# Seven slots of 120 rows in place of eight of 96, and another order of the first stores and loads

## The chip, the cores and the metric

One core of one Trainium2 chip runs the kernel. The metric is the device time of one execution in microseconds, the median of several runs; less is better. One execution was also profiled, and all rows below come from it.

## What is computed

```python
X = np.fft.fft(np.fft.fft(x, axis=1), axis=2).real     # x: 4 x 3008 x 256
t = X.reshape(12032, 256)
h = t @ w_in                                            # 256 x 2048
out = (h * (1.0 / (1.0 + np.exp(-h)))) @ w_out          # 2048 x 256
```

All in fp32. The tables of cosines and sines are made on the host, as is the reordering of `x`.

## The kernel before

The length 3008 is 47 x 64. The transform along it is a 47-point part (`dft47`, a product with a table over 24 folded residues times `GROUPS` = 4 groups of points, so 96 rows, and 24 more rows for the middle point in slot 0) and a 64-point part (`dft64_tile`, L442). A batch of `x` comes in 8 `SLOTS` of 8 points each per row; each slot is loaded (`load_x`, L203), summed (`sum_x`, L338), folded into even and odd (`even_odd_x`, L345) and, in the loop, folded again (`corner_x`, L365). The result of `dft47` is copied out of PSUM, stored to `a_scr` in DRAM and read back in another order (`load_a`, L227) for `dft64_tile`. The transform over the 256 columns is folded into the first weight matrix (`transform_weights`, L497), which gives the even and odd matrices `e`, `o`; the column that doesn't fit goes by `mid_row`, `w_mid`, `e_mid` for the weights and `um`, `mid_rows`, `u_mid` for the data (`dft47_mid`, `dft64_mid`, L509 to L533). All operands of the two layers are split into a high and a low part in fp32r, so each product is three (`split_product`, L453).

A batch is 3 tiles of up to 512 columns, a tile 16 units (one per 128 of the 2048 hidden features). A unit is `layer1` (6 products) on TensorE, `make_h` on DVE (three operations), two SiLU activations on ACT (`silu`, L602), the low part `g_lo` on POOL (`split_g`, L355) and `layer2` (12 products), three units later (`LAG` = 3). PSUM is two halves of a ring (two banks each) and four banks `acc`; who fills a half waits for `freed`, who reads it for `filled`. `schedule` (L63) writes out by hand at which unit the jobs for the next tile or batch stand: `dft64_tile` as "even"/"odd", and four `dft47_part` jobs, per part of slots and kind, after units 18, 19, 30 and 31. In the loop `sum_x`, `even_odd_x` and `corner_x` for the next batch run on POOL.

All transfers are issued by SP in program order on one queue. The start, which the change reorders, is in program order:

- SP (L272 to L305): `x` slot 0, table `dft47`, slots 1 to 7, `fold`, `xm`, `mid47`, then `win` quarters and the stores of `a_first` in turns, `load_a(0, 0)`, `w_mid`, `e_mid`, the first part of `um`, `wout` first half, `u_mid` 0, `wout` second half, the rest of `um`, `u_mid` 1 and 2, `load_a(0, 1)`.
- TensorE (L536 to L560): `dft47_first` for 8 slots (8 products of 128 columns each), four odd weight transforms, `dft47_mid`, even 0, `dft64_mid` for tile 0, even 1, the first tile's `dft64_tile`, `dft64_mid` for tiles 1 and 2, then three `layer1` with even 2 and 3 between them.
- ACT (L643 to L670) and DVE (L737 to L761) copy, round and split what these leave; in the first batch DVE does the folding, and TensorE the last fold, by accumulating two products.

## Time and profile before

| | us |
|---|---|
| median of 3 runs | 868.13 |
| lowest, highest | 867.22, 868.56 |
| the profiled execution, its own time | 867.98 |
| its span | 866.2 |
| TensorE busy | 854.1 |
| POOL, ACT, DVE busy | 558.1, 435.4, 435.1 |

The span runs from the first to the last record of the profile. Its 40 slices of 21.7 us show TensorE full from the second slice to the last but one, and the 16 engines that carry transfers full in the first slice (9 tenths), about half in the next two, and little used later. A record is one instruction; an fp32 product shows as two records, an fp32r product as one. "granted clock" is TensorE's, as a share of full speed. A wait is put down to the event that came last.

### The profile page before, as it was taken

How to read it: one execution, taken by the hardware profiler on the slowest of the kernel's cores; microseconds unless marked ns; L12 is line 12 of the kernel's file. 1: busy time of each engine (PE TensorE's matmuls, PEld its weight loads, DVE VectorE, ACT ScalarE, POOL GpSimd, SP SyncE). 2: the span in 40 equal slices, each digit the busy share in tenths (PEclk: the TensorE clock that was granted, in tenths of full speed). 3: DMA queues.
4: the chain of work that ended last, by engine and by line, in shares of the span. 5: the costliest groups of instructions: out<-in, count | busy, mean ns of one | idle time of the engine just before them, and what ended most of it. 6: DMA issues, size and time to landing. Idle time of an engine off the chain costs nothing.

```text
span 866.2 us, 11289 instructions
## 1 busy us (share of the span) xinstructions
PE 854.1 (99%) x3912; PEld 704.5 (81%) x3912; DVE 435.1 (50%) x660; ACT 435.4 (50%) x474; POOL 558.1 (64%) x321
## 2 busy tenths in 40 slices
PE   6999999999999999999999999999999999999998
PEld 6578878778888888878888887877888888888886
DVE  5375445455555455445545554545545545455552
ACT  2474554554554554555545446455455445545543
POOL 1169978845566996956555897875555555566563
PEclk9999999999999999999999999999999999999999
DMA  9651120030015103012005212003000101000101
GB/s 272 209 143 55 37 89 6 1 121 25 1 51 131 37 19 93 1 50 73 25 0 140 61 37 81 14 0 121 26 1 26 60 0 45 2 1 11 39 1 49
DMA packets 27410, 46.66 MB, mean 54 GB/s; under 512 B 4900, under 2 KB 15880, under 8 KB 27364
## 3 DMA queue, kind: packets, MB, share of 16 engines
q1 hardware_dynamic: 27365, 46.01, 17.7%
q8 instruction: 34, 0.56, 0.3%
q14 instruction: 11, 0.09, 0.0%
HBM read 27.34 MB, written 18.66 MB: 53 GB/s over the span
## 4 chain that ended last, share of the span: by engine, by line
PE 96%; DVE 2%; issue 1%; DMA 0%; ACT 0%; DVEq 0%; ACTq 0%
PE acc L485 20%; PE acc L491 20%; PE acc L487 20%; PE ring L454 10%; PE ring L455 10%; PE ring L456 10%; PE ring L416 2%; PE ring L449 2%; PE acc L505 1%; PE ring L431 1%; PE ring L432 1%; DMA xin<-x_dev 0%; PE ring L531 0%; DVE wo_lo L693 0%; DVE base L708 0%
## 5 line engine op out<-in xcount | busy, mean ns | idle before, releaser
L360 POOL TENSOR_TENSOR g_lo<-g,g_hi 128x1024 fp32r<-128x1024 f32 (+1 forms) x192 | 454.4, 2367 | 271.9 <-ACT g_hi L610 271.8
L608 ACT ACTIVATE g<-h 128x1024 f32<-128x1024 f32 (+1 forms) x192 | 200.5, 1044 | 384.9 <-DVE h L713 384.7
L708 DVE SCALAR_TENSOR_TENSOR base<-u_mid,e_mid,ring 128x512 f32<-128x512 f32 (+1 forms) x192 | 141.3, 736 | 321.2 <-PE ring L456 321.2
L491 PE MATMUL acc<-g_lo,wo_hi 128*128 128x512 f32 (+1 forms) x768 | 297.2, 387 | 0.0
L485 PE MATMUL acc<-g_hi,wo_hi 128*128 128x512 f32 (+1 forms) x768 | 297.1, 387 | 0.0
L487 PE MATMUL acc<-g_hi,wo_lo 128*128 128x512 f32 (+1 forms) x768 | 297.0, 387 | 0.0
L610 ACT ACTIVATE g_hi<-h 128x1024 fp32r<-128x1024 f32 (+1 forms) x192 | 197.1, 1027 | 0.0
L491 PEld LDWEIGHTS acc<-g_lo,wo_hi 128*128 128x128 f32 x768 | 144.5, 188 | 28.2
L485 PEld LDWEIGHTS acc<-g_hi,wo_hi 128*128 128x128 f32 x768 | 144.7, 188 | 27.8
L487 PEld LDWEIGHTS acc<-g_hi,wo_lo 128*128 128x128 f32 x768 | 144.3, 188 | 27.8
L712 DVE TENSOR_TENSOR h<-base,ring 128x512 f32<-128x512 f32 (+1 forms) x192 | 130.0, 677 | 19.4
L713 DVE TENSOR_TENSOR h<-base,ring 128x512 f32<-128x512 f32 (+1 forms) x192 | 128.5, 670 | 0.0
L454 PE MATMUL ring<-uv_hi,e_hi 128*128 128x512 f32 (+1 forms) x192 | 82.2, 428 | 1.0 <-DVE h L713 0.8
L456 PE MATMUL ring<-uv_lo,e_hi 128*128 128x512 f32 (+1 forms) x192 | 74.4, 388 | 0.0
L455 PE MATMUL ring<-uv_hi,e_lo 128*128 128x512 f32 (+1 forms) x192 | 74.4, 387 | 0.0
L454 PE MATMUL ring<-uv_hi,o_hi 128*128 128x512 f32 (+1 forms) x192 | 74.3, 387 | 0.0
L455 PE MATMUL ring<-uv_hi,o_lo 128*128 128x512 f32 (+1 forms) x192 | 74.3, 387 | 0.0
L456 PE MATMUL ring<-uv_lo,o_hi 128*128 128x512 f32 (+1 forms) x192 | 74.3, 387 | 0.0
L454 PEld LDWEIGHTS ring<-uv_hi,e_hi 128*128 128x128 f32 x192 | 36.2, 189 | 11.3 <-issue 3.9
L693 DVE TENSOR_TENSOR uv_lo<-ring,uv_hi 128x512 fp32r<-128x512 f32 (+1 forms) x24 | 16.3, 681 | 57.1 <-ACT uv_hi L599 57.1
L455 PEld LDWEIGHTS ring<-uv_hi,e_lo 128*128 128x128 f32 x192 | 36.2, 189 | 8.8 <-issue 3.4
L454 PEld LDWEIGHTS ring<-uv_hi,o_hi 128*128 128x128 f32 x192 | 36.2, 189 | 7.1
(50 smaller groups left out, 471.8 us busy)
## 6 DMA issues: line engine op xcount, KB each, us to landing
xin<-x_dev SPq DMA_DIRECT2D x28, 384.0 KB, 5.0
out_t<-out_sb SPq DMA_DIRECT2D x32, 256.0 KB, 2.2
a_in<-a_scr SPq DMA_DIRECT2D x48, 128.0 KB, 2.3
a_scr<-a_out SPq DMA_DIRECT2D x12, 384.0 KB, 3.0
out_t<-out_sb SPq DMA_DIRECT2D x16, 241.0 KB, 3.6
win<-w_in SPq DMA_DIRECT2D x4, 512.0 KB, 5.9
wout<-w_out SPq DMA_DIRECT2D x2, 1024.0 KB, 6.9
u_mid<-mid_rows SPq DMA_DIRECT2D x8, 256.0 KB, 3.9
```

The source lines that it names most:

```text
L360: nc.gpsimd.tensor_tensor(g_lo[r % LAG][:, :, 0:WIDTH[j]], g[:, r % 2, :, 0:WIDTH[j]], g_hi[r % LAG][:, :, 0:WIDTH[j]].bitcast(f32), ALU.s ...
L454: nc.tensor.matmul(dst, w_hi, v_hi, start=start, stop=False)
L455: nc.tensor.matmul(dst, w_lo, v_hi, start=False, stop=False)
L456: return nc.tensor.matmul(dst, w_hi, v_lo, start=False, stop=stop)
L485: nc.tensor.matmul(acc[:, a, 0:WIDTH[j]], wo_hi[:, f, w], g_hi[r % LAG][:, s, 0:WIDTH[j]], start=f == 0, stop=False)
L487: nc.tensor.matmul(acc[:, a, 0:WIDTH[j]], wo_lo[:, f, w], g_hi[r % LAG][:, s, 0:WIDTH[j]], start=False, stop=False)
L491: last = nc.tensor.matmul(acc[:, a, 0:WIDTH[j]], wo_hi[:, f, w], g_lo[r % LAG][:, s, 0:WIDTH[j]], start=False, stop=f == FB - 1)
L608: nc.scalar.activation(g[:, r % 2, :, 0:WIDTH[j]], h[:, r % 2, :, 0:WIDTH[j]], ACT.Silu)
L610: nc.scalar.activation(g_hi[r % LAG][:, :, 0:WIDTH[j]], h[:, r % 2, :, 0:WIDTH[j]], ACT.Silu).then_inc(g_hi_ready, 1)
L708: nc.vector.scalar_tensor_tensor(base[:, r % 2, w], u_mid[j][:, :], e_mid[:, f:f + 1], ring[:, half, 0, w], ALU.mult, ALU.add).then_inc(ba ...
L712: nc.vector.tensor_tensor(h[:, r % 2, 0, w], base[:, r % 2, w], ring[:, half, 1, w], ALU.add)
L713: nc.vector.tensor_tensor(h[:, r % 2, 1, w], base[:, r % 2, w], ring[:, half, 1, w], ALU.subtract).then_inc(freed[half], 1)
```

## The change

`GROUPS, SLOTS` become 5 and 7: a slot has 120 rows (24 x 5), the 35 points include the middle one, and points beyond 32 are zeros. A slot is loaded as 128 rows, of which 8 are zeros, in two halves of 2 KB per row. `dft47` has a table of its own for the last part. In the first stage slots 0 to 3 are as before (DVE folds twice, TensorE by two products), slots 4 and 5 together and slot 6 alone are folded fully by DVE (`corner_x`) and need four products each. `xeo` has four buffers instead of two. In the loop the two parts are 4 and 3 slots, with jobs after units 18, 19, 28 and 29.

`dft64_mid` is one product for all batches, with a second product with a unit matrix that turns it (`turn_mid`); `um` is stored once. The two memsets of `o_hi` and `o_lo` row 0 and that of `xin` are gone, the table `fold` holds what they stood for. SP stores rows 0 to 39 of `a_first` (the first tile's) in two pieces, issues the first half of `wout`, `load_a(0, 0)`, `um`, then the other 80 rows, `u_mid` 0, `w_mid`, `e_mid`, and the second half of `wout`. TensorE does the last slot after `dft47_mid`, and five weight transforms ahead of the first tile. ACT and DVE round and split the first half of `wout` around that tile. DVE waits for all stores of `a_first` before its first `make_h`.

The diff, cut to its core:

```diff
-GROUPS, SLOTS = 4, 8
-ROWS1 = K1 * GROUPS
-ROWS0 = ROWS1 + K1
+GROUPS, SLOTS = 5, 7
+ROWS = K1 * GROUPS
+N2_ROWS = GROUPS * SLOTS
+FIRST_ROWS = 2 * PAIRS * GROUPS
 XBUF = 4
+PARTS = [(0, 4), (4, SLOTS)]
+FIRST_GROUPS = [(0, 1), (1, 2), (2, 3), (3, 4), (4, 6), (6, 7)]
+FOLDED_BY_PE = 4
+WEIGHTS = [(odd, q) for odd in (1, 0) for q in range(4)]
...
-DFT47_AFTER = [18, 19, 30, 31]
+DFT47_AFTER = [18, 19, 28, 29]
...
-AM_SLOT, UM_FIRST_SLOT, UV_SLOT, UM_SLOT = SLOTS, SLOTS + 1, SLOTS + 2, SLOTS + 4
-FIRST_SLOT = SLOTS + 5
+GROUP_SLOT = [0, 1, 2, 3, 4, 6]
+AM_SLOT, UT_SLOT, UM_SLOT, UV_SLOT = 5, 7, 8, 9
+FIRST_SLOT = 11
...
+                elif not isinstance(b, int):
+                    sp.wait_ge(xs_ready, b * SLOTS)
+                sp.dma_start(xin[:, c % XBUF].rearrange("p (h s) o d -> p h (s o d)", h=2),
+                             x[b, c].rearrange("h p n -> p h n")).then_inc(x_loaded[c % XBUF], 16)
...
+            def store_a_first(rows, first, end):
+                half, _, read, _ = ring_slot(GROUP_SLOT[[group[1] for group in FIRST_GROUPS].index(end)])
                 sp.wait_ge(freed[half], read)
                 for kind in range(2):
                     dst = a_scr[0, kind].rearrange("k (g i) d -> (k g) i d", g=GROUPS)
-                    sp.dma_start(dst[:, c:c + 2, :], a_first[:, kind, c:c + 2, :]).then_inc(a_stored[kind], 16)
+                    sp.dma_start(dst[rows, first:end, :],
+                                 a_first[rows, kind, first:end, :]).then_inc(a_stored[kind], 16)
...
+            def store_um():
+                half, _, read, _ = ring_slot(UM_SLOT)
                 sp.wait_ge(freed[half], read)
-                sp.dma_start(mid_rows[:, w], um[:, w]).then_inc(um_stored, 16)
+                sp.dma_start(mid_rows.rearrange("b m n -> (b m) n"), um[:, :]).then_inc(um_stored, 16)
+            def store_w_mid():
+                sp.wait_ge(mid_row_ready, 4)
+                sp.dma_start(w_mid.rearrange("(a n) -> a n", a=1),
+                             mid_row[:, :, :].rearrange("a q n -> a (q n)")).then_inc(mid_row_stored, 16)
+            def load_e_mid():
+                sp.wait_ge(mid_row_stored, 16)
+                sp.dma_start(e_mid[:, :], w_mid.rearrange("(f p) -> p f", p=P),
+                             allow_slow_non_contiguous=True).then_inc(e_mid_loaded, 16)
...
-            sp.dma_start(dft47[:, :, :], dft47_t).then_inc(dft47_loaded, 16)
+            sp.dma_start(dft47[:, 0:4, :], dft47_t[:, 0:4, :]).then_inc(dft47_loaded, 16)
             for c in range(1, SLOTS):
                 load_x(0, c)
-            sp.dma_start(fold[:, :, :, :], fold_t).then_inc(fold_loaded, 16)
             sp.dma_start(xm[:, :, :, :], x_mid).then_inc(xm_loaded, 16)
             sp.dma_start(mid47[:, :, :, :], mid47_t).then_inc(mid47_loaded, 16)
+            sp.dma_start(dft47[:, 4:6, :], dft47_t[:, 4:6, :]).then_inc(dft47_end_loaded, 16)
+            sp.dma_start(fold[:, :, :, :], fold_t).then_inc(fold_loaded, 16)
             load_win(0)
-            store_a_first(0)
             sp.dma_start(dft64[:, :, :], dft64_t).then_inc(dft64_loaded, 16)
+            sp.dma_start(ident[:, :], ident_t).then_inc(ident_loaded, 16)
             load_win(1)
-            store_a_first(2)
+            store_a_first(slice(0, FIRST_ROWS), 0, 4)
             load_win(2)
-            store_a_first(4)
+            store_a_first(slice(0, FIRST_ROWS), 4, SLOTS)
             load_win(3)
-            store_a_first(6)
-            load_a(0, 0)
-            sp.wait_ge(mid_row_ready, 4)
-            sp.dma_start(w_mid.rearrange("(a n) -> a n", a=1),
-                         mid_row[:, :, :].rearrange("a q n -> a (q n)")).then_inc(mid_row_stored, 16)
-            sp.wait_ge(mid_row_stored, 16)
-            sp.dma_start(e_mid[:, :], w_mid.rearrange("(f p) -> p f", p=P),
-                         allow_slow_non_contiguous=True).then_inc(e_mid_loaded, 16)
-            store_um(UM_FIRST_SLOT, slice(0, WIDTH[0]))
             load_wout(0)
+            load_a(0, 0, stored=32)
+            store_um()
+            store_a_first(slice(FIRST_ROWS, ROWS), 0, SLOTS)
             sp.wait_ge(um_stored, 16)
             load_mid(0, 0)
+            store_w_mid()
+            load_e_mid()
             load_wout(1)
-            store_um(UM_SLOT, slice(WIDTH[0], COLS))
-            sp.wait_ge(um_stored, 32)
             load_mid(0, 1)
             load_mid(0, 2)
-            load_a(0, 1, ring_slot(UV_SLOT + 1))
+            load_a(0, 1, ring_slot(UV_SLOT + 1), 48)
...
+        def even_odd_x(eng, ops, b, c, n=1):
+            eng.wait_ge(xs_ready, b * SLOTS + c + n)
+            at, to = slice(c % 2, c % 2 + n), slice(c % 4, c % 4 + n)
+            ops.tensor_tensor(xeo[:, to, 0], xs[:, at, 0:2], xs[:, at, 2:4], ALU.add)
+            ops.tensor_tensor(xeo[:, to, 1], xs[:, at, 0:2], xs[:, at, 2:4], ALU.subtract).then_inc(xeo_ready, n)
+        def corner_x(eng, ops, b, c, n=1):
+            eng.wait_ge(xeo_ready, b * SLOTS + c + n)
+            lo, hi = (xeo[:, c % 4:c % 4 + n, :, i, :].rearrange("p i s d -> p s i d") for i in range(2))
+            ops.tensor_tensor(xc[:, 0:2, c:c + n], lo, hi, ALU.add)
+            ops.tensor_tensor(xc[:, 2:4, c:c + n], lo, hi, ALU.subtract).then_inc(xc_ready, n)
...
-            nc.gpsimd.memset(xin[ROWS1:ROWS0, 1:XBUF], 0.0).then_inc(x_zeroed, 1)
             pool.wait_ge(xm_loaded, 16)
             nc.gpsimd.tensor_tensor(xm_eo[:, 0], xm[:, 0], xm[:, 1], ALU.add)
             nc.gpsimd.tensor_tensor(xm_eo[:, 1], xm[:, 0], xm[:, 1], ALU.subtract).then_inc(xm_folded, 1)
-            pool.wait_ge(eo_lo_ready, 4)
-            nc.gpsimd.memset(o_hi[0:1, :].bitcast(f32), 0.0).then_inc(o_row_zero, 1)
-            nc.gpsimd.memset(o_lo[0:1, :].bitcast(f32), 0.0).then_inc(o_row_zero, 1)
...
+                first, end = PARTS[part]
                 pe.wait_ge(freed[half], used)
-                pe.wait_ge(xc_ready, (b - 1) * SLOTS + part * (SLOTS // 2) + SLOTS // 2)
+                pe.wait_ge(xc_ready, b * SLOTS + end)
                 for s in range(2):
-                    at = kind * 2 + s
-                    last = nc.tensor.matmul(ring[0:ROWS1, half, s, :], dft47[0:n, at],
-                                            xc[part][0:n, at].rearrange("p i d -> p (i d)"),
+                    last = nc.tensor.matmul(ring[0:ROWS, half, s, 0:(end - first) * P], dft47_table(kind, s, part),
...
+            def dft47_first(i):
+                half, used, _, _ = ring_slot(GROUP_SLOT[i])
+                first, end = FIRST_GROUPS[i]
+                n = (end - first) * P
+                if GROUP_SLOT[i] >= 2:
                     pe.wait_ge(freed[half], used)
+                pe.wait_ge(xeo_ready if i < FOLDED_BY_PE else xc_ready, end)
                 for kind in range(2):
                     for s in range(2):
-                        at = kind * 2 + s
-                        dst = ring[0:ROWS1, half, 0, at * P:at * P + P]
-                        nc.tensor.matmul(dst, dft47[0:n, at], xeo[0:n, c % 2, s, 0], start=True, stop=False)
-                        last = nc.tensor.matmul(dst, dft47[0:n, at + 2 * kind], xeo[0:n, c % 2, s, 1],
-                                                start=False, stop=True)
+                        dst = ring[0:ROWS, half, kind, s * n:s * n + n]
+                        table = dft47_table(kind, s, int(first >= PARTS[1][0]))
+                        if i < FOLDED_BY_PE:
+                            nc.tensor.matmul(dst, table, xeo[:, first:end, s, 0], start=True, stop=False)
+                            last = nc.tensor.matmul(dst, dft47[0:ROWS, 2 + s] if kind else table, xeo[:, first:end, s, 1],
+                                                    start=False, stop=True)
+                        else:
+                            last = nc.tensor.matmul(dst, table,
+                                                    xc[:, kind * 2 + s, first:end].rearrange("p i d -> p (i d)"),
+                                                    start=True, stop=True)
...
+            def dft64_mid():
+                half, used, _, _ = ring_slot(UT_SLOT)
+                am_half, _, am_read, _ = ring_slot(AM_SLOT)
+                pe.wait_ge(dft64_loaded, 16)
                 pe.wait_ge(freed[half], used)
-                for bank, j in enumerate(tiles):
-                    for i in range(PAIRS):
-                        at, n = pair_columns(j, i)
-                        last = nc.tensor.matmul(ring[0:BATCH, half, bank, at:at + n], am[:, :, j * PAIRS + i],
-                                                dft64[:, 0, P - n:P], start=True, stop=True)
-                last.then_inc(filled, 1)
+                pe.wait_ge(freed[am_half], am_read)
+                nc.tensor.matmul(ring[:, half, 0, 0:BATCH * K1 // 2], dft64[:, 0, :],
+                                 am[:, :, :].rearrange("p b k -> p (b k)"), start=True, stop=True).then_inc(filled, 1)
+            def turn_mid():
+                half, used, _, _ = ring_slot(UM_SLOT)
+                ut_half, _, ut_read, _ = ring_slot(UT_SLOT)
+                pe.wait_ge(ident_loaded, 16)
+                pe.wait_ge(freed[half], used)
+                pe.wait_ge(freed[ut_half], ut_read)
+                nc.tensor.matmul(ring[0:BATCH * K1 // 2, half, 0, 0:P], ut[:, :], ident[:, :],
+                                 start=True, stop=True).then_inc(filled, 1)
...
+            for i in range(FOLDED_BY_PE):
+                dft47_first(i)
+            pe.wait_ge(dft47_end_loaded, 16)
+            dft47_first(4)
+            dft47_mid(AM_SLOT)
+            dft47_first(5)
             pe.wait_ge(fold_loaded, 16)
-            transform_weights(1, range(4))
-            dft47_mid(AM_SLOT)
-            transform_weights(0, [0])
-            pe.wait_ge(dft64_loaded, 16)
-            half, _, read, _ = ring_slot(AM_SLOT)
-            pe.wait_ge(freed[half], read)
-            dft64_mid(UM_FIRST_SLOT, [0])
-            transform_weights(0, [1])
+            transform_weights(0)
+            dft64_mid()
+            transform_weights(1)
+            turn_mid()
+            transform_weights(2)
+            transform_weights(3)
+            transform_weights(4)
             for parity in range(2):
                 half, used, _, _ = ring_slot(UV_SLOT + parity)
                 dft64_tile(0, parity, half, used, 0)
-            dft64_mid(UM_SLOT, range(1, TILES))
-            pe.wait_ge(o_row_zero, 2)
-            pe.wait_ge(eo_lo_ready, 4 + 1)
+            transform_weights(5)
+            pe.wait_ge(eo_lo_ready, 5)
             for r in range(LAG):
                 half, used, _, _ = ring_slot(FIRST_SLOT + r)
                 layer1(0, r, half, used, ring_slot(UV_SLOT + 1))
                 if r < 2:
-                    transform_weights(0, [2 + r])
+                    transform_weights(6 + r)
...
+            def copy_a_first(i):
+                half, _, _, fill = ring_slot(GROUP_SLOT[i])
+                first, end = FIRST_GROUPS[i]
                 act.wait_ge(filled, fill)
-                nc.scalar.activation(a_first[:, :, c, :],
-                                     ring[0:ROWS1, half, 0].rearrange("p (k n) -> p k n", k=2),
-                                     ACT.Copy).then_inc(freed[half], 1)
+                for kind in range(2):
+                    last = nc.scalar.activation(
+                        a_first[:, kind, first:end].rearrange("p i (s d) -> p s i d", s=2),
+                        ring[0:ROWS, half, kind, 0:(end - first) * DIM].rearrange("p (s i d) -> p s i d", s=2, d=P),
+                        ACT.Copy)
+                last.then_inc(freed[half], 1)
...
+            for i in range(5):
+                copy_a_first(i)
+            copy_mid(am[:, :, :].rearrange("p b k -> p (b k)"), AM_SLOT)
+            copy_a_first(5)
+            round_eo(0)
+            copy_mid(ut[:, :], UT_SLOT)
+            round_eo(1)
+            copy_mid(um[:, :], UM_SLOT)
+            round_eo(2)
+            round_eo(3)
+            round_wo(0)
+            round_eo(4)
             for parity in range(2):
                 half, _, _, fill = ring_slot(UV_SLOT + parity)
                 round_uv(0, parity, half, fill)
+            round_wo(1)
+            round_eo(5)
             for r in range(LAG):
+                half, _, read, _ = ring_slot(FIRST_SLOT + r)
                 if r < 2:
+                    round_eo(6 + r)
+                if r > 0:
+                    round_wo(1 + r)
...
+            for i, (first, end) in enumerate(FIRST_GROUPS):
+                for c in range(first, end):
+                    if c >= 2:
+                        dve.wait_ge(xeo_ready, c - 1)
+                    sum_x(dve, nc.vector, 0, c)
+                if i >= 4:
+                    dve.wait_ge(filled, GROUP_SLOT[end - 5] + 1)
+                even_odd_x(dve, nc.vector, 0, first, end - first)
+                if i >= FOLDED_BY_PE:
+                    corner_x(dve, nc.vector, 0, first, end - first)
+                else:
+                    dve.nop().then_inc(xc_ready, end - first)
+            for t in range(4):
+                split_eo(t)
+            split_wo(0)
+            split_eo(4)
             for parity in range(2):
                 split_uv(0, 0, parity, (UV_SLOT + parity) % 2, 0)
+            split_wo(1)
+            split_eo(5)
 
             dve.nop().then_inc(acc_read_dve, 2)
             for a in range(2, 4):
                 dve.nop().then_inc(out_stored[a], 16)
+            for kind in range(2):
+                dve.wait_ge(a_stored[kind], 48)
             dve.wait_ge(e_mid_loaded, 16)
             for r in range(LAG):
                 make_h(0, r, (FIRST_SLOT + r) % 2, FIRST_SLOT + r + 1)
                 if r < 2:
+                    split_eo(6 + r)
+                if r > 0:
+                    split_wo(1 + r)
```

## Rows read from the trace of the kernel before

**Rows 1.** The page's first part: busy time, share of the span, instructions.

```profile
PE 854.1 (99%) x3912; PEld 704.5 (81%) x3912; DVE 435.1 (50%) x660; ACT 435.4 (50%) x474; POOL 558.1 (64%) x321
```

**Rows 2.** Table by stretch: from:to, length, busy per engine, PEclk (granted clock), DMA share, GB/s.

```profile
5.00:10.00 5.00, 3.47 (x16) 3.50 (x17) 3.41 (x7) 0.20 (x1) 0.00 (x0) 1.00 1.04 270
...
65.00:800.00 735.00, 735.00 (x3312) 609.30 (x3311) 370.36 (x560) 374.70 (x400) 502.71 (x292) 1.00 0.14 42
```

**Rows 3.** Chain of waits, first 66 us: start us, us, engine, tile, line, records.

```profile
0.76 4.12 DMA xin<-x_dev
...
6.53 0.71 PE ring L431 x2
...
32.88 0.92 PE ring L531 x8
...
35.71 0.91 PE ring L449 x8
...
63.23 0.49 PE ring L454
```

**Rows 4.** Timeline of TensorE: start us, us, line, operands, records, idle before them.

```profile
7.04 0.64 PE L432 MATMUL ring<-xeo,dft 120*96 120x128 f32 x2
7.46 0.63 PE L431 MATMUL ring<-xeo,dft 120*96 120x128 f32 x2
...
12.85 0.38 PE L432 MATMUL ring<-xeo,dft 120*96 120x128 f32 x2
13.07 0.38 PE L431 MATMUL ring<-xeo,dft 120*96 120x128 f32 x2
...
23.12 7.03 PE L505 MATMUL acc<-win,fold 128*128 128x512 f32 x16
...
37.96 1.91 PE L531 MATMUL ring<-dft,am 128*4 128x128 f32 x16 [0.46 <-DVE uv_lo L693]
...
58.03 0.49 PE L454 MATMUL ring<-uv_hi,e_hi 128*128 128x482 f32 x1 [0.82 <-DVE h L713]
```

**Rows 5.** Chain over the whole span, one `dft47_part`; and the records of L416.

```profile
115.12 1.72 PE ring L416 x4
...
L416 PE MATMUL ring<-xc,dft x48: 590/592/596, 115.0 to 588.9; 120*96 120x512 f32 x24, 96*96 96x512 f32 x24
```

**Rows 6.** Timeline of DVE, the first folds and the first `make_h`.

```profile
4.90 0.69 DVE L342 TENSOR_TENSOR xs<-xin 120x512 f32<-120x512 f32 x1 [4.90 <-DMA xin<-x_dev]
5.63 0.43 DVE L349 TENSOR_TENSOR xeo<-xs 120x256 f32<-120x256 f32 x1
...
41.50 0.72 DVE L708 SCALAR_TENSOR_TENSOR base<-u_mid,e_mid,ring 128x482 f32<-128x482 f32 x1 [2.71 <-PE ring L456]
42.25 0.66 DVE L712 TENSOR_TENSOR h<-base,ring 128x482 f32<-128x482 f32 x1
...
44.39 1.21 DVE L693 TENSOR_TENSOR wo_lo<-wout,wo_hi 128x1024 fp32r<-128x1024 f32 x1
```

**Rows 7.** Transfers of two stretches: 5 to 10 us, then 17.3 to 17.9 us.

```profile
DMA packets 382, 1.35 MB, mean 270 GB/s; under 512 B 52, under 2 KB 52, under 8 KB 382
...
DMA packets 134, 0.25 MB, mean 410 GB/s; under 512 B 14, under 2 KB 14, under 8 KB 134
```

**Rows 8.** Issues of transfers: count, KB each, us to landing (`wout`: its second half).

```profile
a_scr<-a_out SPq DMA_DIRECT2D x12, 384.0 KB, 3.0
...
e_mid<-w_mid SPq DMA_DIRECT2D x1, 8.0 KB, 2.8
...
wout<-w_out SPq DMA_DIRECT2D x1, 1024.0 KB, 8.4
```

**Rows 9.** Timeline of SP's queue: start us, us of issuing, line, transfer.

```profile
36.22 0.43 SPq L255 DMA_DIRECT2D wout<-w_out  x1
41.00 0.28 SPq L250 DMA_DIRECT2D mid_rows<-um  x1
44.75 0.81 SPq L245 DMA_DIRECT2D u_mid<-mid_rows  x2
```

259 lines of the change are left out of this document (101 added, 158 removed).

## The prediction

> **What bounds the kernel now.** I read four views in this order: busy shares, the table by stretch, the chain of waits, and then each engine's timeline from 0 to 75 us. TensorE is busy 99% of the span [rows 1], and from 65 to 800 us it is busy 735.00 of 735.00 us [rows 2]. So in the loop only TensorE work counts: what is taken from DVE, ACT, POOL or the queue there is worth nothing, what is taken from TensorE is worth its whole length. The chain [rows 3] says the same of most of the start: first load, DVE's folding, then TensorE without a break from 6.53 to 37.5 us. From 41.5 to about 63 us the chain runs through DVE (`make_h`, `split_eo`, `split_wo`), with a few short gaps on TensorE. The change can therefore gain (a) TensorE work in the loop, (b) TensorE work ahead of the first tile, (c) the DVE-led stretch after it; and (c) begins when `e_mid`, `mid` and the first `layer1` product are all there.
>
> **Loop, the sure part.** Each of three passes has four `dft47_part` jobs, each of two fp32 products of 512 columns (four records), 1.72 us [rows 5]. With slots 4 to 6 in the second part, two of the four jobs have 384 columns. The contraction and output rows (120 where there were 96 or 120) don't set a product's length: 96-row and 120-row forms both stand at 592 ns in the trace's grouping, and the row here shows one of them [rows 5]. Gain 2 x 1.72 x 0.25 x 3 = 2.6 us. The moved jobs (28, 29 for 30, 31) are covered: the sums of slot 6 come on POOL after unit 24, ahead of the `g_lo` that TensorE waits for anyway. Bounds 2.5 to 2.6: a record of 128 columns takes 0.109 us [rows 4], one of 512 takes 0.43, so hardly any of it is fixed.
>
> **First stage, TensorE.** Eight slots of eight products of 128 columns. In the first 5.2 us of work two records are 0.43 us apart, later 0.22 [rows 4], while the granted clock in the table by stretch stays at 1.00 [rows 2]; 128 fp32 columns in 0.218 us are the level of 2.4 GHz, 0.43 that of 1.2 GHz. At the higher level the stage is 64 x 0.218 = 14.0 us. Afterwards it is four slots of eight, 7.0 us, one group of four products of 256 columns, 1.74, and one of four of 128, 0.87: 9.6 us. Gain 4.4 us. Then `dft64_mid`: 0.92 and 1.91 us [rows 3, 4] become one product of 48 columns and one of 128, together about 0.3. Gain 2.5 us.
>
> **First stage, what feeds it.** A slot is now 128 x 4 KB = 512 KB (480 or 384 before), moved as runs of 2 KB where it was 4 KB. Over 5 to 10 us the engines were full [rows 2] and moved 270 GB/s, in 330 packets of 4 KB (1.35 MB in 382, of which 52 are tiny); over 17.3 to 17.9 us, on `win` with two 2 KB runs per partition (0.25 MB in 134), 410 GB/s [rows 7]. The new load has just that form, so I take 2 KB in 0.087 us per engine: 1.4 us a slot instead of 1.5 to 2.0. The other end, 270 GB/s, is 1.95 us a slot; that is rival B. By the nearer row the first slot lands at about 4.3 us instead of 4.88 [rows 3] and TensorE starts 0.6 us earlier; slots 1 to 6 land at about 6.4, 7.8, 9.2, 10.5, 11.9 and 13.3. DVE: a sum 0.69, each half of a fold 0.43 [rows 6]; the group of slots 4 and 5 adds two sums, two folds and two corner sums of 512 elements, each about 0.69, and ends near 15.4 us, when TensorE ends slot 3 (5.95 + 5.2 at the low level + the rest at the high one = 15.5). So the four corner operations on DVE are hidden, with next to no slack: 0 to 0.5 us lost. ACT now has two copies per group; slot 6 needs the half that the copy of slots 4 and 5 frees (1.1 us), of which `dft47_mid` hides 0.8. Its group ends near 19.5 us, where the eight slots ended at 23.1 [rows 4].
>
> *A rule against it.* The trace moved 270 GB/s in 4 KB runs and 410 in 2 KB runs [rows 7]. The Trainium skill (DMA: Bandwidth & Descriptors, "Why small descriptors are slow") says that every packet costs a small fixed number of cycles besides its bytes, and finds packetizing worth it only for very small runs. By that rule halving the run gains nothing, the slots stay at some 1.95 us, and the time would be rival B's.
>
> **To the first tile.** `win` 0 and 1 are there in time. `win` 2 is queued behind the first store (four slots, 40 rows), lands near 21.5, needed at 23.3. `win` 3 is queued on SP behind the wait for slot 6's copy (20.4), lands near 25; needed at 25.0. Then comes the point I think is late: SP issues `load_wout(0)` (1 MB) ahead of `load_a(0, 0)`. The transfers of this queue come out in order: the 16 KB `mid_rows` store issued at 41.00 behind `wout` released SP only at 44.7, when that 1 MB, issued at 36.22 with 8.4 us to landing, was in [rows 8, 9]. So `a_in` lands near 29.8, while TensorE, after five `transform_weights` of 1.75 us, is ready at 28.6: 1.2 us of new stall (0 to 2). The first tile starts at about 29.9 instead of 35.7 [rows 3]. The 80 remaining rows (1,120 KB) are stored behind it and hurt only what follows.
>
> **e_mid and the DVE stretch.** SP's order is now: `um`'s store, the 80 rows, wait for `um`, `u_mid` 0, `w_mid`, wait, `e_mid`, then the second half of `wout`. The 80 rows in runs of 7 KB are not in the trace. From the loop's stores of 384 KB (3.0 us to landing, [rows 8]) less some 2 us for issue and landing they take about 2.8 us, by the 270 GB/s of 4 KB loads 4.3. The queue is free of them at 31.5 to 33, `w_mid` has landed at 33.6 to 35, and `e_mid` takes 2.8 us from issue to landing [rows 8]: 36.5 to 38. I take 37.3. DVE's new wait for 48 on `a_stored` (its `base` and `h` lie where `a_first` lay) is over by 34; queued behind it is only `make_h`. The first `layer1` ends near 34.1. So DVE's first `base` is at 37.3 instead of 41.50 [rows 6], a gain of 4.2 us, and what is late next is no longer TensorE but this short chain of transfers. Between that `base` and the first product after the second tile at 63.23 [rows 3] DVE had 21.7 us; now `split_wo(0)` and `(1)` are done before it, beside the tile. That takes two operations of 1.2 us and a contended third one's surplus [rows 6], 3.2 us, and 18.5 are left (walked through unit by unit: `h` 1.9 us each, `split_eo` 0.6, two `split_wo`, ACT's two activations 2.0 each and POOL's 2.3 behind them, which end before TensorE asks). Second half of `wout`: landed near 40, asked for at 41. Gain of start: 4.2 + 3.2 = 7.4 us.
>
> **Sum.** The span 866.2 loses 7.4 + 2.6 = 10.0 us. The profiled execution's own time is 867.98, 1.8 us above its span, and 0.15 below the median of 868.13. 867.98 - 10.0 = **858.0 us**. The check from the other side: TensorE's own limit. 4.4 + 2.5 + 0.6 + some 1.9 us of gaps (0.46 of them at 37.96 [rows 4]) + 2.6 = 12.0, so nothing below 856.0 can come out. The four corner operations, the extra products' wait, `ident` and the padded rows of tables are in the above; the dropped memsets of POOL at 32 to 35.5 us and of `xin` were beside other work: nothing.
>
> **Rivals.** *A, forecast:* first tile at 30, `base` at 36.5 to 39; 856.8 to 860.2. *B, loads in halves are no faster than whole ones:* slot 4, 5 and 6 land at 13.6, 15.6 and 17.6; slots 4 and 5 are folded at 19.1, slot 6 done on TensorE at 23.1, as now. The tile slides to 33.6, `base` to 41.7, so only the 3.2 of DVE's stretch, some 0 of the start and 2.6 of the loop are left: 862.2. For it: 4 KB loads hold 270 GB/s from 5 us on; against it: `win` [rows 7]. *C, TensorE's limit:* stores and transfers quick enough that `base` never waits: 856.0 to 856.8. *D, slower:* TensorE waits for DVE's folds, for `win` 3, for `a_in` and for `h`, four gaps within 25 us, just after it reached the higher level. If it fell back to 1.2 GHz at the first of them (15.5 us) and stayed there until the DVE stretch ends, some 19 us of its work would double, of which 4 fall into waits: +15, 873. It decides from 14 us of work at the low level on; below that the 10.0 us cover it. Against it: after gaps of 0.46 and 0.82 us at 37.96 and 58.03 the products that follow are as short as before [rows 4]. The Trainium skill (TensorE: Matmul & The Clock Gate, Part 1) states that the throttled state is the default and that activity releases it, which is the mechanism of D. *E, nothing to measure:* delays of the start eat the first stage's gain and the DVE stretch stays, 866 to 869.
>
> **Chances.** A 0.62, B 0.22, C 0.08, D 0.04, E 0.04. Range 856.0 to 863.0: C to B, with what their bounds add. About 0.2% (1.7 us) is what a measurement of this kernel tells from no change. Faster: A, B, C and a part of E, 0.93; the rest of E, 0.03, within; slower D, 0.04.
>
> **What would show it.** Right: two L416-like jobs per pass at 1.29 us; slot 1's load landed by 6.6 us; slot 6's group done near 19.5; the first tile waiting for `a_in` rather than for TensorE; DVE's first `base` near 37 with `e_mid` as what ended its wait; the first product after the second tile near 55.8. B shows itself in slot 4's landing after 13 us; D in 128-column records 0.43 us apart after 12 us; C in a first `base` that waited for TensorE. I am wrong if the queue takes transfers out of order, or if the 7 KB stores take much longer than 4 us.

## The result, and the profile after

The changed kernel takes 862.62 us (median of 8 runs, 861.15 to 865.15), the kernel before 867.81 (8 runs beside it). The ratio is 0.9944, 95% interval 0.993 to 0.9958: faster, by 0.6%, but by 5.2 us where 10.0 were forecast. The time lies inside the forecast range, 0.4 us below its upper end, and the gain is about half of the predicted one.

The profiled execution of the changed kernel took 864.01 us, with a span of 862.1 us. Its busy shares:

```profile
PE 847.0 (98%) x3844; PEld 700.7 (81%) x3844; DVE 436.8 (51%) x659; ACT 432.5 (50%) x477; POOL 539.9 (63%) x303
```

TensorE is busy 7.1 us less than in [rows 1] (854.1), although some of its work now runs at a lower clock, and the span is 4.1 us shorter. Table by stretch (stretch, its length, busy us and instruction counts of PE, PEld, DVE, ACT and POOL, granted clock, DMA share, GB/s), to be read against [rows 2]:

```profile
5.00:10.00 5.00, 4.33 (x20) 4.30 (x21) 2.83 (x7) 0.56 (x2) 0.00 (x0) 1.00 1.01 348
...
20.00:27.50 7.50, 6.68 (x24) 3.00 (x22) 1.38 (x2) 3.87 (x10) 0.00 (x0) 1.00 0.67 200
27.50:35.00 7.50, 4.18 (x12) 1.92 (x13) 1.85 (x3) 2.84 (x5) 0.00 (x0) 1.00 0.99 315
35.00:37.50 2.50, 2.50 (x15) 2.50 (x14) 2.02 (x3) 0.57 (x1) 0.00 (x0) 0.53 0.48 140
37.50:40.00 2.50, 2.50 (x7) 1.23 (x7) 1.42 (x2) 1.60 (x3) 0.00 (x0) 0.79 0.13 9
...
65.00:800.00 735.00, 735.00 (x3322) 612.05 (x3321) 373.27 (x564) 375.05 (x400) 492.19 (x278) 1.00 0.14 45
```

Three things are new. TensorE idles for 3.3 of the 7.5 us from 27.5 on. It then runs 2.5 us at a mean granted clock of 0.53, close to the lower of its two levels, and 2.5 more at 0.79. The DMA engines, full behind it (0.99), are busy only 0.67 of the time from 20 to 27.5 us. TensorE's timeline (start us, us busy, line, operation; in brackets the idle time just before and what ended it) says where it waited:

```profile
16.44 1.96 PE L447 MATMUL ring<-xc,dft 120*120 120x256 f32 x8 [0.77 <-DMA dft<-dft_t]
...
19.57 1.13 PE L447 MATMUL ring<-xc,dft 120*120 120x128 f32 x8 [0.36 <-ACT a_first L611]
...
22.26 0.32 PE L546 MATMUL ring<-am,dft 128*128 128x48 f32 x2
...
24.30 0.42 PE L556 MATMUL ring<-ident,ut 128*48 128x128 f32 x2
...
27.45 3.70 PE L520 MATMUL acc<-win,fold 128*128 128x512 f32 x8 [0.82 <-DMA win<-w_in]
34.46 3.19 PE L465 MATMUL ring<-dft,a_in 128*128 128x98 f32 x16 [3.32 <-DMA a_in<-a_scr]
37.44 2.44 PE L520 MATMUL acc<-win,fold 128*128 128x512 f32 x4
```

The first tile starts at 34.46, after 3.32 us of waiting for `a_in`, not at 29.9, and takes 3.19 us where it took 1.95 in the kernel before. TensorE was ready for it at 31.14, where 28.6 was forecast. SyncE's queue shows why (us of issuing, not of transfer; [rows 9] before):

```profile
21.43 0.66 SPq L226 DMA_DIRECT2D a_scr<-a_first  x2
22.14 0.40 SPq L290 DMA_DIRECT2D win<-w_in  x1
22.58 0.84 SPq L275 DMA_DIRECT2D wout<-w_out  x1
24.59 3.48 SPq L248 DMA_DIRECT2D a_in<-a_scr  x4
28.11 0.43 SPq L260 DMA_DIRECT2D mid_rows<-um  x1
28.58 0.89 SPq L226 DMA_DIRECT2D a_scr<-a_first  x2
34.64 0.36 SPq L255 DMA_DIRECT2D u_mid<-mid_rows  x1
35.05 0.29 SPq L264 DMA_DIRECT2D w_mid<-mid_row  x1
38.39 0.38 SPq L269 DMA_DIRECT2D e_mid<-w_mid  x1
38.81 1.21 SPq L275 DMA_DIRECT2D wout<-w_out  x1
```

`a_in`'s four transfers took 3.48 us to issue behind `win` and `wout`, and landed 6.4 us after that. `um`, behind them, took 6.5 us to land and held SyncE until 34.64; `w_mid` and `e_mid` then took 3.3 and 2.9 us one after the other. DVE's timeline, against [rows 6]:

```profile
7.62 0.69 DVE L357 TENSOR_TENSOR xs<-xin 120x512 f32<-120x512 f32 x1 [2.10 <-DMA xin<-x_dev]
...
41.49 0.72 DVE L737 SCALAR_TENSOR_TENSOR base<-u_mid,e_mid,ring 128x482 f32<-128x482 f32 x1 [0.26 <-DMA e_mid<-w_mid]
...
47.57 1.27 DVE L722 TENSOR_TENSOR wo_lo<-wout,wo_hi 128x1024 fp32r<-128x1024 f32 x1 [0.26 <-ACT wo_hi L661]
48.77 0.70 DVE L737 SCALAR_TENSOR_TENSOR base<-u_mid,e_mid,ring 128x482 f32<-128x482 f32 x1
...
50.64 2.13 DVE L722 TENSOR_TENSOR wo_lo<-wout,wo_hi 128x1024 fp32r<-128x1024 f32 x1
...
54.68 0.71 DVE L737 SCALAR_TENSOR_TENSOR base<-u_mid,e_mid,ring 128x482 f32<-128x482 f32 x1
```

The first `base` stands at 41.49, where it stood before (41.50). So the whole gain ahead of it was used up in waits and in TensorE's lower clock, and what is left is some of the DVE stretch and the loop. The chain of waits (start, us, what) says which waits came last between 27 and 48 us:

```profile
27.48 6.94 DMA a_in<-a_scr
34.46 3.19 PE ring L465 x16
37.65 2.23 PE acc L520 x4
...
46.49 1.06 ACT wo_hi L661
```

It goes from `a_in` through the tile, the transforms and the first products to ACT's third rounding of `w_out`, and from there to the third `base` (48.77). `w_mid`, `e_mid` and the first `base` are not on it, but they are close to it: from the first `base` to the third DVE has only two noted gaps, 0.38 and 0.26 us. The same chain shows the DVE stretch's end and the loop's products, against [rows 3, 5]:

```profile
61.99 0.49 PE ring L470
...
113.88 1.72 PE ring L425 x4
...
159.97 1.29 PE ring L425 x4
```

63.23 before against 61.99 is 1.24 us; four jobs of 1.72 became two of 1.72 and two of 1.29, three times, 2.58 us; together 3.8 of the span's 4.1.

A milestone makes the experiments easy to read. In 16 of 18 profiles of the changed kernel and its variants, span less the start of DVE's fifth `base` is 807.2 to 807.5 us (862.1 less 54.68 here; runs 12 and 13 have 808.2 and 808.0). It is 810.3 before, 2.9 more, of which the loop is 2.6. So nearly every difference between these profiles is made ahead of the fifth `base`. From the first `base` to the fifth it was 14.42 us before (41.50 to 55.92), and is 12.5 to 13.2 in all of the variants. What remains is when the first `base` starts.

Runs of the changed kernel spread more than those of before (861.15 to 865.15 against 866.99 to 868.56), and the spread goes with the mean granted clock: three runs at 1.0 took 861.15 to 861.56, four at 0.998 took 862.61 to 864.01, the one at 0.996 took 865.15.

### The profile page after: what moved, and what is told of

It reads as the page before. It is cut to its first block, busy times and chain, and to the rows that moved or that the text cites. A ratio compares the mean times of both kernels' runs of the same rounds, so it can differ in the third digit from the quotient of the medians.

```text
span 862.1 us, 11124 instructions
## 1 busy us (share of the span) xinstructions
PE 847.0 (98%) x3844; PEld 700.7 (81%) x3844; DVE 436.8 (51%) x659; ACT 432.5 (50%) x477; POOL 539.9 (63%) x303
## 4 chain that ended last, share of the span: by engine, by line
PE 94%; DMA 2%; DVE 1%; issue 1%; ACT 1%; SPq 1%; DVEq 0%; ACTq 0%
PE acc L501 20%; PE acc L507 20%; PE acc L503 20%; PE ring L470 10%; PE ring L471 10%; PE ring L472 10%; PE ring L465 2%; PE ring L425 2%; DMA a_in<-a_scr 1%; DMA xin<-x_dev 1%; PE acc L520 1%; DMA dft<-dft_t 1%; PE ring L447 0%; SPq L248 0%; DMA a_scr<-a_first 0%
```

## The experiments

Theory Q: SyncE's queue between 20 and 38 us (its order, the backlog of `wout`) holds `a_in` and `e_mid`, and with them the first `base`. Rivals: W, TensorE's clock falls after the waits that the change makes, and that costs the rest; S, the new form of the `x` loads gave little or much; T, TensorE's and ACT's own work after the tile holds `base`, whatever the queue does. All medians stand beside the kernel before in the same comparison (867.4 to 868.2 us). The letters inside each expectation are its own, and there is no run 14.

**1. `a_in` ahead of `wout`.** The parts of `w_out` are rounded and split after the tile, so that they don't wait in front of it.

```diff
             load_win(3)
-            load_wout(0)
             load_a(0, 0, stored=32)
+            load_wout(0)
```

> The changed kernel with load_a(0, 0) issued ahead of the first half of w_out instead of behind it; so that ACT and DVE don't stand at a w_out that is not there, their first two parts of w_out are rounded after the first tile. Theory Q (order of the queue: the 1 MB ahead is what makes a_in land at 34.4 us): a_in lands before 31 us, the first tile starts at about 31.1, right behind the weight transforms, with no 3.3 us wait and no fall of the clock (the tile's 16 records take 1.9 us, not 3.2). DVE's first base stays near 41, since um, the 80 rows and e_mid have the same bytes ahead of them; the time is 0.5 to 2 us under the changed kernel's. Theory I (issuing and engines are slow in 20 to 28 us, whatever the order): a_in lands after 32.5, the tile starts later than 32.5 and the time is within 0.5 us of the changed kernel's.

Median 863.01 us (860.73 to 864.01), ratio 0.995 [0.9937, 0.9962]; the profiled run has a span of 858.9 at clock 1.0. Its queue and its first `base`:

```profile
24.44 1.76 SPq L248 DMA_DIRECT2D a_in<-a_scr  x4
26.25 0.43 SPq L275 DMA_DIRECT2D wout<-w_out  x1
...
39.16 0.72 DVE L737 SCALAR_TENSOR_TENSOR base<-u_mid,e_mid,ring 128x482 f32<-128x482 f32 x1 [1.08 <-DMA e_mid<-w_mid]
```

The tile starts at 30.44 with no wait: Q is right on `a_in`. `base` is 2.3 us earlier in this profile. Yet the median did not move. The profiled execution is the fastest of the five (860.73), and the other four have a clock of 0.996 to 0.998. In the profile TensorE waits later instead, for `h`; that such waits are what lowers the clock in the other four is likely, but no trace of them shows it.

**2. One transform more ahead of the tile**, to fill the wait for `a_in`.

```diff
             transform_weights(4)
+            transform_weights(5)
             for parity in range(2):
                 ...
-            transform_weights(5)
```

> The changed kernel with the sixth weight transform (1.7 us of TensorE work) put ahead of the first tile, into the wait for a_in. Theory K (the 3.3 us wait itself lets TensorE fall to the 1.2 GHz level, and that costs part of the difference between runs of 859 and of 863 us): the wait shrinks to 1.6 us, the tile's 16 records take about 1.9 us instead of 3.2, the granted clock is 1.00 from 35 to 40 us, and the time is 1 to 2.5 us lower. Theory E (only the arrival of e_mid at 41.3 us sets what follows, the clock's fall lies in its shadow): first layer1 ends earlier, DVE's first base stays at 41.5, and the time is within 0.5 us of the changed kernel's.

861.97 us (860.91 to 862.8), 0.9933 [0.992, 0.9946]. All five timed runs are at clock 1.0. The wait for `a_in` was cut to 1.66 us and the tile takes 2.05:

```profile
34.56 2.05 PE L465 MATMUL ring<-dft,a_in 128*128 128x98 f32 x16 [1.66 <-DMA a_in<-a_scr]
```

The tile starts no earlier, and the fall of the clock is gone. `base` stands at 40.65, 0.84 earlier, but that is not the clock's doing: it waited for `e_mid`, issued 0.88 earlier because `w_mid`'s store took 2.4 us here and 3.3 there. The median's 0.65 us is inside what the intervals leave open, so the price of the clock's fall is not measured; that the runs at a lowered clock are gone is.

**3. 48 rows ahead in place of 40** (`FIRST_ROWS = 48`).

> The changed kernel with 48 rows of a_first stored ahead and 72 behind, instead of 40 and 80 (40 rows divide over 10 of the 16 engines, 48 over all). Theory U (the stores of 40 rows load a part of the engines, and everything queued on these comes late: engines 43 to 76 per cent busy from 20 to 27.5 us): win's last quarter lands by 26.4 instead of 27.4, SP is released for load_a by 23.8 instead of 24.6, a_in and e_mid come about 1 us earlier, time 0.5 to 1.5 us lower. Theory I (SP's issuing and the arrival time of slot 6 set these times): no landing moves by more than 0.3 us, time within 0.5 us; the 72 rows on 12 engines may even cost up to 0.6 us of e_mid.

862.45 us (861.48 to 863.59), 0.9946 [0.9933, 0.9959]: no difference. SyncE issued `a_in` at 24.74, against 24.59: the number of rows stored ahead is not what holds the issue. In this profile, of the fastest execution, the tile started at 33.58 all the same.

**4 to 6. The form of the `x` loads.** Rows of 4 KB in place of two runs of 2 KB (4), 120 rows in place of 128 (5), 96 rows of 4 KB with the rest zeroed, which leaves a fifth of the points out of the computation (6).

```diff
-                sp.dma_start(xin[:, c % XBUF].rearrange("p (h s) o d -> p h (s o d)", h=2),
-                             x[b, c].rearrange("h p n -> p h n")).then_inc(x_loaded[c % XBUF], 16)
+                sp.dma_start(xin[0:ROWS, c % XBUF].rearrange("p (h s) o d -> p h (s o d)", h=2),
+                             x[b, c].rearrange("h p n -> p h n")[0:ROWS]).then_inc(x_loaded[c % XBUF], 16)
```

(the edit of run 5)

> The changed kernel with each slot of x loaded as rows of 4 KB instead of two halves of 2 KB; the same bytes. Theory R (2 KB runs move 340 to 400 GB/s, 4 KB runs 270): 5 to 10 us shows 270 GB/s, slot 1 lands at about 8 us, slots 5 and 6 at 16 and 18 us; slot 6's group ends some 2.5 to 3.5 us later, and the time rises by 2 to 3 us. Theory S (the size of a run makes no difference, the 348 GB/s of the changed kernel are due to 128 rows on 16 engines): landings within 0.3 us of the changed kernel's, the same time within 0.5 us.

> The changed kernel with the 120 used rows of each slot loaded, without the 8 rows of zeros. Theory W (how rows fall on the 16 engines sets the rate: 128 rows give each engine 8, the kernel before had 96 and 270 GB/s): 120 rows leave an engine without work or the split uneven, the rate over 5 to 10 us falls from 348 to 330 GB/s or less, slot 6 lands at most 1 us later; time within 0.7 us of the changed kernel's, as DVE's folds hide most of it. Theory V (the rate belongs to the new layout of x in DRAM, not to the number of rows): the rate stays at 348, the slots land 0.1 us earlier each.

> One look at the rate of loading alone: rows of 4 KB as in the kernel before, but only 96 of the 128 rows of each slot, the others held at zero, so a fifth of the points is left out of the computation. Theory W (96 rows, six to an engine, load at 270 GB/s; 128 rows of the same 4 KB at 370): over 5 to 10 us 260 to 285 GB/s, slot 1 lands 1.9 us after slot 0's table or later. Theory V (96 rows were slow before for another reason, as where the rows lay in DRAM): 340 GB/s or more.

Median 863.09 us (860.42 to 866.82), 0.9949 [0.9929, 0.9969] for run 4; 867.56 (865.72 to 870.49), 0.9999 [0.9987, 1.0011] for run 5; 861.31, one run, for run 6. The transfers from 5 to 10 us, first the changed kernel, then each of the three:

```profile
DMA packets 904, 1.74 MB, mean 348 GB/s; under 512 B 55, under 2 KB 55, under 8 KB 904
```

```profile
DMA packets 509, 1.85 MB, mean 370 GB/s; under 512 B 57, under 2 KB 57, under 8 KB 509
```

```profile
DMA packets 599, 1.17 MB, mean 233 GB/s; under 512 B 30, under 2 KB 30, under 8 KB 599
```

```profile
DMA packets 403, 1.40 MB, mean 280 GB/s; under 512 B 61, under 2 KB 61, under 8 KB 403
```

Pieces of 2 KB and of 4 KB move at nearly the same rate; the number of rows makes the difference: 128 rows 348 and 370 GB/s, 96 rows 280 (270 before, [rows 7]), 120 rows 233. The eight zero rows that the change loads are worth 5 us (867.56 against 862.62): without them the change brings nothing. Run 5 also shows the clock's part:

```profile
20.26 3.74 PE L447 MATMUL ring<-xc,dft 120*120 120x256 f32 x8 [3.79 <-DVE xc L372]
```

After a wait of 3.79 us the eight products take 3.74 us, not 1.96, and the table by stretch has the clock at 0.50 from 20 to 25 us. For 120 rows the Trainium skill (DMA: Bandwidth & Descriptors, "Why a DMA increments its semaphore by 16 and not by 1") states how a transfer is spread: over the largest number of engines up to 16 that divides its slowest dimension, so 15 for 120 rows and 16 for 128 or 96. By that rule 96 rows use as many engines as 128, yet run 6 has 280 GB/s and run 4 has 370; and with 15 engines in place of 16, 348 would become 326 (an estimate from that page's rule and the 348 of the trace), not 233. So the number of engines alone does not explain the rates, and their cause stays open.

**7. Window 3 ahead of the second store**, behind whose wait it was queued.

```diff
             load_win(2)
-            store_a_first(slice(0, FIRST_ROWS), 4, SLOTS)
             load_win(3)
+            store_a_first(slice(0, FIRST_ROWS), 4, SLOTS)
             load_wout(0)
```

> The changed kernel with the last quarter of w_in issued ahead of the second store of the first tile's rows. It takes away the wait of SP for slot 6 (21.4 us) in front of that quarter. Theory N: the quarter lands by 24 us, the fourth weight transform doesn't wait (0.8 us before), but a_in (34.4) and e_mid (41.3) have the same transfers ahead of them and come less than 1 us earlier, so that the wait ahead of the first tile grows by what the transform gains; time within 1 us. Theory M (the late quarter is what the start waits for): first tile and e_mid 1.5 to 2 us earlier, time 1.5 to 2 us lower.

860.09 us (859.29 to 860.88), 0.9909 [0.9893, 0.9924], 2.5 us below the changed kernel. SyncE, TensorE and DVE here:

```profile
16.57 2.01 SPq L290 DMA_DIRECT2D win<-w_in  x2
22.93 0.80 SPq L226 DMA_DIRECT2D a_scr<-a_first  x2
23.77 0.40 SPq L275 DMA_DIRECT2D wout<-w_out  x1
25.98 1.76 SPq L248 DMA_DIRECT2D a_in<-a_scr  x4
...
33.24 2.05 PE L465 MATMUL ring<-dft,a_in 128*128 128x98 f32 x16 [1.67 <-DMA a_in<-a_scr]
...
39.28 0.72 DVE L737 SCALAR_TENSOR_TENSOR base<-u_mid,e_mid,ring 128x482 f32<-128x482 f32 x1 [0.58 <-DMA e_mid<-w_mid]
```

TensorE no longer waits for window 3, the wait for `a_in` is 1.67 us, and no run falls below a clock of 0.999. The engines' idle time from 20 to 27.5 us is still there (busy share 0.71, against 0.67 in the changed kernel). Here `a_in` took 1.76 us to issue although the megabyte of `wout` stands right ahead of it; in the changed kernel, where `win` and `wout` had both been issued within 2.5 us, it took 3.48.

**8. All of it at once:** window 3 first, `a_in`, `um`, the 80 rows, `u_mid`, `w_mid`, and only then `wout` and `e_mid`.

> Another order of the queue, nothing else changed in what is computed: last quarter of w_in ahead of the second store, a_in and um ahead of w_out, the 80 rows, u_mid, w_mid, then the first half of w_out, then e_mid; ACT and DVE round the first half of w_out after the first tile. Theory Q (each 1 MB or 1.1 MB ahead in the one queue costs what it takes to move, and e_mid's arrival plus 20 us is the first product after the second tile): um lands by 28 us instead of 34.6, e_mid by 37.5 instead of 41.3, first tile at 30 without a wait, DVE's first base at 37 to 38, the time 857.5 to 860. Theory F (the transfers of a few KB take their 3 us each whatever is ahead, and TensorE's work or w_out takes over as the bound): e_mid lands after 39, time over 860.5.

864.84 us (863.97 to 866.62), 0.9969 [0.9957, 0.9982]: slower than the changed kernel. `a_in` and `um` were in time, but `wout`, now the last, was what ACT and DVE stood at:

```profile
45.38 0.77 PE L470 MATMUL ring<-uv_hi,e_hi 128*128 128x482 f32 x1 [5.74 <-DVE h L742]
```

After that wait of 5.74 us the clock is 0.50 from 45 to 50 us.

**9. `e_mid` read early, by single elements.** 

> The changed kernel with e_mid read from w_out's memory early in the start, so nothing waits for w_mid's way through DRAM (w_mid is still stored and SP still waits for it; the middle column of the weights is wrong in what is computed). Theory C (e_mid's arrival at 41.3 us is the last of three things that DVE's first base waits for; u_mid comes at 38, the 80 rows earlier): the first base is at 38 to 39, ended by u_mid, and the time falls by 1.5 to 2.5 us. Theory G (the base is late because TensorE is: first tile at 34.5, then the low level): the first base stays after 40.5 and the time moves by less than 0.7 us.

862.53 us (861.46 to 864.2), 0.9933 [0.9918, 0.9947]. It says little on `e_mid`, whose values are not the right ones here: the early read in 4-byte pieces stopped SyncE for 3.6 us at the first window's load, and `a_in` was issued at 27.17 instead of 24.59. The same read on run 1's kernel (run 13) gave 862.76 (861.31 to 865.74), where 859 or less was expected if only two waits hid each other; SyncE stopped for 4.1 us there, too, and the first `base` stood at 42.08, behind `u_mid`. Runs 17 and 18 repeat the test with a read that is cheap.

**10. The 80 rows in the idle stretch** ahead of `a_in`, on their own semaphore, on run 7's order; `wout` behind `um`, the parts of `w_out` rounded later.

```diff
+            store_a_first(slice(FIRST_ROWS, ROWS), 0, SLOTS, a_rest)
             load_a(0, 0, stored=32)
             store_um()
-            store_a_first(slice(FIRST_ROWS, ROWS), 0, SLOTS)
+            load_wout(0)
```

> The queue in another order, on top of the one that has w_in's last quarter first: the other 80 rows are stored right behind the first tile's, while SP waits for these to land, with a semaphore of their own; then a_in, um, the first half of w_out, u_mid, w_mid, e_mid. w_out's first half is rounded after the first tile. Theory Q (one queue in order, busy only 60 per cent from 20 to 25 us; work put there costs nothing): um lands by 29.5, e_mid by 37, first tile at 29.5 to 31 without a long wait, first base at 37 to 38, time 857.5 to 859.5, under the 860.1 of the order with only w_in's quarter moved. Theory F (w_out's first half, 1 MB in 1 KB runs, takes 8 to 9 us from issue to landing and ACT stands at it): ACT waits for w_out until after 37, the time is 861 or more.

861.14 us (860.94 to 864.02), 0.9931 [0.9919, 0.9943]. The tile is at 30.56 after 0.55 us of waiting, but the first `base` is at 39.29, as in run 7: 2.7 us of an earlier tile bring nothing. So a late `a_in` is not the whole of the missing gain. `e_mid` was issued at 34.98 and took 3.3 us, and DVE stood at the halves of `w_out`, now loaded late:

```profile
37.02 2.36 DVE L724 TENSOR_TENSOR wo_lo<-wout,wo_hi 128x1024 fp32r<-128x1024 f32 x2 [1.33 <-ACT wo_hi L663]
```

**11. All 120 rows ahead** (the split undone).

```diff
-            store_a_first(slice(0, FIRST_ROWS), 0, 4)
+            store_a_first(slice(0, ROWS), 0, 4)
             load_win(2)
-            store_a_first(slice(0, FIRST_ROWS), 4, SLOTS)
+            store_a_first(slice(0, ROWS), 4, SLOTS)
```

> Undoes one part: all 120 rows of a_first are stored in the two pieces ahead of w_in's quarters, none later. Theory P (the split brings the first tile's a_in forward and costs e_mid what it gives): a_in lands 1 to 2 us later than 34.4, e_mid up to 1.5 us earlier than 41.3 since the 1,120 KB behind it are gone; the time within 1 us of the changed kernel's, with the longer wait ahead of the tile and more of the low clock in it. Theory S (the split is what makes the start short): time 2 us or more higher.

862.52 us (862.37 to 864.32), 0.9943 [0.9928, 0.9957]: the same as the changed kernel. TensorE waits for window 3 instead (3.43 us, and the products after it run at a clock of 0.68 from 30 to 35 us), and the tile is at 35.01. The split, one of the change's main parts, buys nothing measurable in this order. From 30 to 35 us the DMA engines are busy only 0.37 of the time and move 86 GB/s, while `a_in` is still under way: here it was not the bytes ahead that kept it until 35.

**12. `wout`'s second half ahead of `w_mid` and `e_mid`** (the second part of the change undone).

```diff
             load_mid(0, 0)
+            load_wout(1)
             store_w_mid()
             load_e_mid()
-            load_wout(1)
```

> Undoes the other part: the second half of w_out ahead of w_mid and e_mid, as in the kernel before relative to u_mid. Theory Q (order of the one queue, 1 MB costs 3 us or more): w_mid lands 3 to 4 us later, e_mid at 44 to 46 instead of 41.3, first base with it, and the time rises by 2.5 to 4 us. Theory G (TensorE sets the stretch): under 1 us.

865.9 us (864.6 to 867.52), 0.9975 [0.9966, 0.9984]: this part of the change is worth 3.3 us.

```profile
44.51 0.72 DVE L737 SCALAR_TENSOR_TENSOR base<-u_mid,e_mid,ring 128x482 f32<-128x482 f32 x1 [4.50 <-DMA e_mid<-w_mid]
```

**15 and 16. On run 7's order:** `a_in` ahead of `wout` as in run 1 (15), or the transform ahead of the tile as in run 2 (16).

> The order with w_in's last quarter ahead of the second store (860.1 us), and besides a_in ahead of w_out's first half, whose rounding comes after the first tile. Theory E (e_mid's way through the queue is the bound now): the tile loses its wait of 1.7 us, e_mid moves by less than 0.7 us (39.1), time 859.3 to 860.8. Theory T (the tile's wait still costs): time under 859.2.

> The order with w_in's last quarter ahead of the second store (860.1 us), and besides the sixth weight transform, 1.7 us of TensorE work, in the wait ahead of the first tile. Theory E (e_mid's way is the bound): the tile's wait is gone, e_mid where it was, time within 0.7 us of 860.1 and no run with a granted clock under 0.999. Theory T: time under 859.2.

862.84 us (862.46 to 864.41), 0.9948 [0.9936, 0.9961] for 15; 859.96 (859.52 to 860.42), 0.9907 [0.9893, 0.9921] for 16. Run 15 has the earlier tile (30.62 against 32.75) and the later `base` (40.85 against 38.43). TensorE, left without work after its earlier tile, waits, and the next product takes 0.77 us instead of 0.49:

```profile
42.88 0.77 PE L470 MATMUL ring<-uv_hi,e_hi 128*128 128x482 f32 x1 [2.53 <-DVE h L742]
```

Run 16's longest wait behind the first stage is 1.41 us, and all its runs are at clock 1.0.

**17 and 18. `e_mid` read early by a cheap load**, on the changed kernel and on run 7's. It is read from `w_out`, so the middle row of the transformed weights is left out of the result.

```diff
             def load_e_mid():
                 sp.wait_ge(mid_row_stored, 16)
-                sp.dma_start(e_mid[:, :], w_mid.rearrange("(f p) -> p f", p=P),
-                             allow_slow_non_contiguous=True).then_inc(e_mid_loaded, 16)
+
+            def load_e_mid_early():
+                sp.dma_start(e_mid[:, :], w_out[0:P, 0:FB]).then_inc(e_mid_loaded, 16)
```

> The changed kernel with e_mid filled early from w_out's memory in rows of some tens of elements, ahead of the first window, so that its place in the queue costs no more than one ordinary transfer (e9's and e13's four-byte read stood 3.6 to 4 us there). The numbers in e_mid are wrong, so the middle row's share of the output is. SyncE still waits for the middle row's store before it issues the second half of w_out. Theory Q (e_mid's landing holds the first base): it was issued at 38.39 and landed 41.3; without it the first base starts at u_mid or the first product of layer one, 39.5 to 40.5, and the time falls by 1 to 2 us, to 860.6 to 861.6. Theory T (TensorE's and ScalarE's chain after the second tile holds it): base at 41.2 to 41.6 as before, time 862.0 to 863.0.

> The same edit on e7 (fourth window ahead of the second store), whose first base stood at 39.28 with e_mid as what ended last. The numbers in e_mid are wrong here too. Theory Q: base at 37.5 to 38.5, time 858.6 to 859.4, against 860.1 for e7. Theory T: base 39 to 39.5 and 859.9 to 860.3.

860.98 us (860.6 to 862.44), 0.9924 [0.9908, 0.9941] for 17; 859.7 (858.79 to 859.96), 0.9905 [0.9888, 0.9921] for 18. Both first `base` operations, 17 then 18, have no wait noted:

```profile
38.18 0.71 DVE L739 SCALAR_TENSOR_TENSOR base<-u_mid,e_mid,ring 128x482 f32<-128x482 f32 x1
```

```profile
36.43 0.71 DVE L739 SCALAR_TENSOR_TENSOR base<-u_mid,e_mid,ring 128x482 f32<-128x482 f32 x1
```

They are 3.31 and 2.85 us earlier than with `e_mid` in the queue (41.49, 39.28). Most of that is an `a_in` that landed earlier in these profiles: the tile is at 32.80 and 31.05 instead of 34.46 and 33.24, and in run 17 it takes 2.05 us instead of 3.19. In run 17 the store of `w_mid` was over at 36.1; an `e_mid` behind it, with its 2.9 us, would have landed at 39.0, 0.8 us after the `base` that did start. So `e_mid`'s read is worth at most about 1 us, and in the profile of the changed kernel just the 0.26 us by which it came after DVE's other work: the chain through the tile and the chain through `um`, `w_mid` and `e_mid` end nearly together, and both hang on `a_in`. Neither Q nor T has it all: Q is right on `a_in`, T on what follows the tile. In the medians the gain is 1.6 us on the changed kernel and 0.4 on run 7's, the latter inside the intervals. From the first `base` to the fifth it is 13.18 us in both, against 12.51 in run 7: DVE is held there by ACT's rounding of `w_out`, and 0.7 us are given back.

## Why the prediction missed, step by step

- **Loop: right.** 2.58 us, as forecast (2.6).
- **First stage on TensorE and `dft64_mid`: about right.** The last group ended at 20.7 us, 23.1 before, 19.5 forecast; the two products in place of `dft64_mid` hold TensorE for 0.5 us (0.16 and 0.35 from each start to the next), where 0.3 was forecast. Most of the 1.2 us late is a wait of 0.77 us that the prediction had at 0 to 0.5: `dft47`'s end table landed at 16.3, behind all the slots, and DVE's corner sums ended at 16.3 as well, instead of 15.4. TensorE started 0.86 us earlier (0.6).
- **What feeds it: size half right, reason wrong.** The slots came at 348 GB/s, midway between 270 and the 410 that was taken; the second was summed at 7.62 where it was to land at 6.4. The prediction gave run length as the reason. Runs 4 and 6 show that it is the 128 rows. The rule of the Trainium skill (DMA: Bandwidth & Descriptors, "Why small descriptors are slow"), set there against the forecast, agrees with the trace in that pieces of 4 KB bring hardly more than pieces of 2 KB (370 and 348 GB/s); the conclusion drawn from it, 1.95 us a slot, does not hold.
- **"So `a_in` lands near 29.8": the step that failed first.** It landed at 34.4. The order of SyncE was read correctly (`load_wout(0)` ahead of `load_a(0, 0)`), and with the order turned round the tile starts at 30.44 (run 1); the size of the delay was not. Against the forecast, the store was issued 1 us later, `win` 3 was held behind its wait and landed at 27.4 instead of 25, and the four transfers took 3.48 us to issue. What kept them another 6.4 us is only in part known: in run 11 they landed as late with the engines mostly idle. "Stored behind it and hurt only what follows" was too simple as well. The queue's transfers overlap: from 30 to 34.4 us, with `a_in` not yet in, 130 packets of 2 to 8 KB moved, which only the 80 rows (7 KB pieces) have, some 0.9 of their 1.15 MB. That this delays `a_in` is not shown: run 11, which has all its rows ahead and none behind, gets `a_in` no sooner.
- **"TensorE ... is ready at 28.6": failed by 2.5 us.** It was ready at 31.14, of which 1.2 come from the first stage and 0.82 from the wait for `win` 3. So even an `a_in` at 29.8 would not have given a tile at 29.9.
- **"I take 37.3" for `e_mid`: failed, 41.3.** It inherits `a_in`'s delay, since `um` is queued behind it, and `w_mid` (3.3 us, where about 2 were counted) and `e_mid` (2.9, as forecast) are serial. That the order is a gain was right: run 12 puts 3.3 us on it. Runs 17 and 18 show that the words "what is late next is no longer TensorE but this short chain" were right by 0.3 to 1 us only, as TensorE's chain was late by nearly as much. Gain of this part: 0.0 us instead of 4.2. An early `a_in` alone does not bring it: the tile starts at 30.4 to 30.6 in runs 1, 10 and 15, near the forecast, and their medians are 863.01, 861.14 and 862.84.
- **"18.5 are left": failed by 2.0.** From the first `base` to the product after the second tile it is 20.5 us (41.49 to 61.99), a gain of 1.2 instead of 3.2. Two of the four `split_wo` did move ahead. But the fourth still takes 2.13 us, so the surplus that was to go with them stayed, and DVE stands for 0.38 and 0.26 us at ACT's roundings ahead of the third, at 47.57. Those pieces make up some 1.5 of the 2.0 us; the rest stays open.
- **Rival D was real, its price was not.** It put the fall at 15 us with a chance of 0.04. The evidence given against it, unchanged products after gaps of 0.46 and 0.82 us, was from gaps shorter than the 1.2 us that the forecast itself contained. In the changed kernel a wait of 3.32 us is followed by 2.5 us at 0.53 and 2.5 at 0.79; after that the clock is back. The tile takes 3.19 us for 1.95 and the transform 2.23 for 1.72, 1.7 us together. Both lie on the chain, but with `e_mid` where it was, DVE's gaps up to the third `base` leave only 0.6 to 0.8 us to be won. Runs at clock 1.0 take 1.1 to 1.5 us less than the median of 862.62; that need not be the clock's price, since a late `a_in` makes both. The Trainium skill (TensorE: Matmul & The Clock Gate, Part 1), whose rule was cited for D, has activity releasing the throttle; the trace agrees, with 0.53 and 0.79 after the wait and 1.00 from 40 us on, while TensorE works without a break.
- **Rival B's number came out (862.2) by luck, not by its mechanism.** The slots were not slow: the fifth's sum is at 11.82 on DVE, without a wait, where B had it landing at 13.6.

Terms: 10.0 forecast, less 4.2 (`base` not earlier), less 2.0 (DVE stretch) is 3.8, and with 0.3 that lies behind the fifth `base` the 4.1 of the spans. The median of 862.62 lies 1.4 us below its profiled execution, that of before (867.81) 0.2 below its own, which is the rest of the 5.2. What stays open: the clock's share by itself, why the same order lands `a_in` at 34.4 in one run and at 32.7 in another (run 17), why `w_mid`'s store takes 2.2 us in some profiles and 3.9 in another, and what of the 12.5 to 13.2 us between first and fifth `base` could still go.

The best version that computes the whole result is run 16: 859.96 us, 2.7 below the changed kernel and 7.9 below the one before, from two lines moved. Run 7 (860.09), with one of the two, cannot be told from it.

## What to carry to other kernels

Cost a move in a DMA queue by everything that stands ahead of it: transfers ahead can delay not just the data but the issuing of what follows, and a load queued behind another's wait comes late by that wait. When work is taken away ahead of a fixed chain of transfers, expect a wait in its place, and look at whether it comes in one piece: with useful work moved into it the clock stayed up in all timed runs (runs 2 and 16), after one long wait it often fell. A transfer padded to 128 rows can be quicker than the exact one; try it before cutting bytes. And check a forecast at its second path too: here the tile's chain and `e_mid`'s ended so close together that none of the moves tried brought more than 2.7 us.

## What the runs showed of the hardware that was not expected

- Rate of loads by rows, the engines' busy share at 0.97 or more: 128 rows 348 to 370 GB/s, 96 rows 270 to 280, 120 rows 233. Pieces of 2 or 4 KB made little difference (348 and 370 at 128 rows).
- Issuing four transfers took 1.76 us in run 1, and also in run 7 behind a 1 MB transfer issued 2.2 us before; it took 3.33 (run 2) and 3.48 us (the changed kernel) with 1.5 MB issued within 2.5 us before.
- In run 11 `a_in`, four transfers of 128 KB, landed at 35.0 us although the engines were busy only 0.37 of the time from 30 us on.
- TensorE's waits of 3.32 us (the changed kernel), 3.79 (run 5), 5.74 (run 8), 3.43 (run 11), 2.61 (run 4), 2.53 (run 15) and 2.33 (run 9) were each followed by stretches with a mean granted clock between 0.50 and 0.91. Waits of 1.66 us (run 2) and 1.67 (run 7) were not, nor was one of 2.30 us in run 6 or of 2.85 us in run 7 at 17.94, so the length alone does not tell.
- Reading 128 x 16 elements singly stopped the queue for 3.6 to 4.1 us at the load behind it.
